# A job list of its own for the fifth of six bodies of a chunked recurrence

### Which function is being tuned?

```python
for t in range(S):
    y[:, :, t] = np.einsum('bhd,bhde->bhe', rt, state)
    Sa = np.einsum('bhde,bhe->bhd', state, at)
    state_decay = state * wt[:, :, None, :] - np.einsum('bhd,bhe->bhde', Sa, bt)
    state = state_decay + np.einsum('bhd,bhe->bhde', vt, kt)
```

### What was edited?

The fifth body is built from a new list LATE in place of STEP. LATE has the same jobs for this body (those for a step beyond the sixth are dropped from STEP by the program). The 15 remaining `sub:1` stand near the front: ten before the first score `st:0:0:0`. `unsplit` follows the first chunk's outputs, and `mj`, `diag` and `mt` stand between the second chunk's `sa`, `st` and `xn`. Fetches of table pieces begin at the front.

```diff
+LATE = """
+fetch:0 sat:0:0:0 ta:1:0:0 sub:1 sub:1 sub:1 sub:1 sat:0:0:1 sa:0:0:1 ta:1:0:1 sub:1 sub:1 sub:1 tb:1:1:3 sa:0:0:0
+ta:1:0:3 ta:1:0:2 sub:1 sub:1 sub:1 st:0:0:0:0 st:0:0:0 akv:1:0:0:0 akv:1:0:0 st:0:0:1:0 st:0:0:1 sub:1 sa:0:0:3
+tb:1:1:2 akv:1:0:1:0 akv:1:0:1 st:0:0:2:0 xn:0:0:0 st:0:0:2 sub:1 halve:0 put:0 fetch:1 st:0:0:3:0 akv:1:0:2:0
+akv:1:0:2 st:0:0:3 sub:1 akv:1:0:3:0 sa:0:0:2 tb:1:1:1 tb:1:1:0 akv:1:0:3 xn:0:0:2 xn:0:0:1 xn:0:0:3 y:0:0:0:0 y:0:0:0
+sub:1 y:0:0:1:0 y:0:0:1 sub:1 tb:1:0:0 tb:1:0:1 y:0:0:2:0 y:0:0:2 xt:0:0:1 halve:1 put:1 fetch:2 tb:1:0:3 sat:0:1:1
+sat:0:1:0 y:0:0:3:0 y:0:0:3 chunk:1:0:0 unsplit:1:0:0 xt:0:0:0 sa:0:1:0 sa:0:1:1 sa:0:1:3 mj:1:0:0 st:0:1:1:0 xn:0:1:0
+st:0:1:1 mj:1:0:1 tb:1:0:2 sa:0:1:2 diag:1:0:0 st:0:1:0:0 st:0:1:3:0 st:0:1:0 mt:1:0:0 st:0:1:2:0 st:0:1:2 mt:1:0:1
+st:0:1:3 xn:0:1:1 xn:0:1:2 xn:0:1:3 y:0:1:0:0 y:0:1:1:0 y:0:1:2:0 y:0:1:1 y:0:1:0 halve:2 put:2 y:0:1:2 y:0:1:3:0
+y:0:1:3 xt:0:1:0 pu:1:0:0 pu:1:1:0 pu:1:0:1 pu:1:1:3 pu:1:1:2 xt:0:1:1 pu:1:0:3 pu:1:0:2 pu:1:1:1 chunk:1:1:0
+"""
...
         return out
 
     order = jobs(START, -1)
-    for g in range(STEPS - 1):
+    for g in range(STEPS - 2):
         order += jobs(STEP, g)
+    order += jobs(LATE, STEPS - 2)
     order += jobs(LAST, STEPS - 1)
```

### What did one profiled run look like?

One profiled execution on the slowest core, in us unless ns is written; L12 is line 12 of the kernel. 1 busy time (PEld: TensorE's weight loads), 2 busy tenths in 40 slices (PEclk: granted clock), 3 DMA queues, 4 the chain that ended last, 5 costly groups with the idle time before them and its releaser, 6 DMA issues.

```text
span 927.4 us, 26341 instructions
## 1 busy us (share of the span) xinstructions
PE 851.2 (92%) x11113; PEld 810.7 (87%) x11113; DVE 609.8 (66%) x1219; ACT 411.9 (44%) x784; POOL 172.2 (19%) x191
## 2 busy tenths in 40 slices
PE   1779989989989989979798999999999999999998
PEld 1669878889879889979797899999999999999998
DVE  8995877877877876543476647757477564775522
ACT  2574337346336346334364255623466234652311
POOL 2350371470371470241000000000000000000000
PEclk9768999998999999979999999999999999999999
DMA  9751475574575573336950010002000020000000
GB/s 314 226 186 48 167 245 165 191 230 149 180 241 168 189 224 105 84 102 216 354 223 0 2 52 22 1 1 74 1 22 1 1 73 1 22 2 1 22 22 22
DMA packets 58677, 100.79 MB, mean 109 GB/s; under 512 B 28529, under 2 KB 40562, under 8 KB 54898
## 3 DMA queue, kind: packets, MB, share of 16 engines
q1 hardware_dynamic: 58562, 99.11, 32.4%
HBM read 76.40 MB, written 22.70 MB: 107 GB/s over the span
## 4 chain that ended last, share of the span: by engine, by line
PE 41%; DVE 9%; ACT 1%; issue 1%; DVEq 0%; ACTq 0%
PE psum L1390 18%; PE psum L1450 10%; PE psum L1416 8%; PE psum L1470 2%; DVE stats L1259 1%; PE psum L1486 1%; DVE res L1269 1%; DVE hid L1205 1%; DVE cv L1282 1%; DVE res L1250 1%; DVE cv L1280 1%; DVE tok L1261 1%; DVE xn L1194 1%; DVE gs L1200 1%; DVE res L1251 1%
## 5 line engine op out<-in xcount | busy, mean ns | idle before, releaser
L1390 PE MATMUL psum<-xn,w 128*128 128x384 f32 x640 | 125.2, 339 | 0.2 <-DVE xn L1194 0.2
L1390 PEld LDWEIGHTS psum<-xn,w 128*128 128x128 f32 x640 | 110.5, 188 | 1.1 <-issue 0.6
L1390 PE MATMUL psum<-xs,w 128*128 128x384 f32 x512 | 95.8, 339 | 5.3 <-PEq L1601 3.1
L1390 PEld LDWEIGHTS psum<-xs,w 128*128 128x128 f32 x512 | 90.1, 191 | 5.8 <-issue 5.8
L1416 PE MATMUL psum<-w,gs 128*128 128x320 f32 x576 | 90.1, 310 | 5.4 <-DVE gs L1200 5.3
L1416 PEld LDWEIGHTS psum<-w,gs 128*128 128x128 f32 x576 | 86.2, 188 | 7.3 <-DVE gs L1200 7.2
L732 PE MATMUL bank<-at,kb 64*64 64x64 f32 x1536 | 52.6, 238 | 32.6 <-DMA xi<-in_xi 19.0
L732 PEld LDWEIGHTS bank<-at,kb 64*64 64x64 f32 x1536 | 47.4, 148 | 36.7 <-DMA xi<-in_xi 19.0
L543 DVE TENSOR_TENSOR inv<-inv,outer 128x31 f32<-128x31 f32 (+15 forms) x186 | 64.9, 349 | 6.4
L445 POOL TENSOR_TENSOR xi<-xi,w_end 40x320 f32<-40x320 f32 x44 | 31.0, 722 | 201.1 <-DVE xi L568 170.0
L1280 DVE SCALAR_TENSOR_TENSOR cv<-hp,conv,cv 128x768 f32<-128x768 f32 x32 | 32.6, 1018 | 51.8 <-ACT cv L1091 51.8
(11 more groups left out here) (129 smaller groups left out, 1670.2 us busy)
## 6 DMA issues: line engine op xcount, KB each, us to landing
kb<-in_kb SPq DMA_DIRECT2D x24, 512.0 KB, 7.7
rt<-in_rt SPq DMA_DIRECT2D x12, 1024.0 KB, 8.2
w_in<-in_tables SPq DMA_DIRECT2D x13, 499.0 KB, 3.6
high_scratch<-w_in SPq DMA_DIRECT2D x13, 499.0 KB, 4.5
low_scratch<-w_in SPq DMA_DIRECT2D x13, 499.0 KB, 3.9
at<-in_a SPq DMA_DIRECT2D x6, 1024.0 KB, 5.1
zt<-in_vt SPq DMA_DIRECT2D x12, 512.0 KB, 8.9
w_in<-in_w SPq DMA_DIRECT2D x18, 260.0 KB, 4.4
```

The source lines that it names most:

```text
L1390: last = mm(ps[bank][:, 0:HALF], a[:, 128 * f:128 * f + 128], y[:, HALF * half:HALF * (half + 1)], start=(i == 0), stop=(i == len(every) - 1))
```

### What were the times without the change?

| what | value |
|---|---|
| median of 3 runs | 935.38 us (931.06 to 938.28) |
| the profiled execution | 929.59 us, span 927.4 us |
| TensorE busy | 851.2 us (92%) |
| VectorE busy | 609.8 us (66%) |
| ScalarE busy | 411.9 us (44%) |
| GpSimd busy | 172.2 us (19%) |
| mean granted TensorE clock | 0.965 of full speed |

### Faster or slower?

Run time went down by 0.85%.

Twenty runs of the changed kernel have a median of 926.88 us (920.33 to 932.24), twenty of the kernel before 934.66 us. The ratio is 0.9915, 95% interval 0.9894 to 0.9937: faster by 0.85%, or 7.9 us (5.9 to 9.9). The forecast was 928.4 us, between 922 and 935.

What follows compares the result with a forecast made beforehand. TensorE was taken to set the pace, busy or waiting for one serial passage. Removing 4.9 us idle and 2.8 us half clock (7.7 us), less 0.7 us of stalls, gave 7 us off 935.4: 928.4 us, range 922 to 935.

Steps and rivals of the forecast that it cites:

- The mechanism: End of the fifth body: merge jobs run while the second chunk's scores, states and outputs fill TensorE; 7 us off.
- Idle time removed: TensorE before the merge product, its second half and the first pu matmuls: 2.62, 1.99 and 0.30 us, 4.9 us removed.
- stalls at the scores and the transposes: Fifth body, ten updates ahead of the first score: 0.7 us of stalls added there and at the inverse transposes.
- Half clock removed: 128 merge matmuls, the next 64 and 16 of pu at clock 0.50: 0.73 + 0.72 + 1.34 = 2.8 us removed.
- Late scores cost little: Fifth body's first score drained about 3.6 us later; six rotating banks absorb most, next use of that bank about 4.5 us later.
- Loads of the tables move along: Table loads hang on the last pu job and the stores, so they move forward and should not eat the gain.

### Why was the prediction right?

The main cause of the 0.85% is that a serial passage at the end of the fifth body is now filled. Before, the inverse chain's last updates, two transposes, the copies and two merge products followed each other with nothing beside them for TensorE, and it idled 2.62, 1.99 and 0.30 us and ran the matmuls behind at a granted clock of 0.50. From the fifth body's first `sat` to that of the last body TensorE took 61.82 us before and takes 55.11 us. The forecast of 7 us off stands beside 6.71 us in this stretch and 7.9 us (5.9 to 9.9) in the timed runs. The mechanism was as forecast; that the sum comes so close is in part luck, since a half-clock term 0.4 us too small and a cost of 0.65 us that was left out nearly cancel.

Point by point:

- **Idle time removed: forecast 4.9 us.** Right as the gross term. 0.41 us before the first merge job (for the transpose) and 0.35 us before two score jobs (for ScalarE's copy into `kb_tok`) are new, so 4.15 us net. These 0.76 us stand beside the 0.7 us that the forecast had put down for stalls at the scores and the transposes.
- **Half clock removed: forecast 2.8 us.** It is 3.17 us, because the forecast left out the `xt` job, 1.07 us instead of 0.69. The clock reads 1.00 through the whole stretch now. A run of the kernel before with matmuls put in whose results nothing uses, so that TensorE was busy ahead of the second merge half, confirmed most of the size: from that half to the last body's `sat` it took 11.69 us instead of 13.69, although a wait before `pu` was 0.39 us longer. The 0.73 us of the first merge half is a loss only together with the wait behind it: with the chain alone at the front that half took 2.21 us instead of 3.13, the wait behind it 2.93 us instead of 1.99, and the second half started 5.1 us after the first all the same. The Trainium skill, page "TensorE: Matmul & The Clock Gate", part "The HAM clock gate", says that the clock has two levels and that a hardware monitor picks one by how busy the engine has recently been; the rows agree, with 0.50 behind the idle passage and 1.00 once it is filled.
- **Late scores cost little: forecast 3.6 us later, and 0.7 us of stalls together with the transposes.** The scores cost nothing: up to the second chunk's `sa` both kernels take 27.84 us, although VectorE takes up the first score 2.8 us later. In two other runs with the same updates at the front it came 3.6 us later and cost nothing either. The margin is thin. In the run with the chain alone at the front it came 5.0 us later, because TensorE had got further ahead of VectorE in the fourth body of that execution, and `xn` waited 1.10 us for its bank. That leaves room for about 3.9 us, just over the 3.6 forecast.
- **Not in the forecast: cutting the scores up.** Between the merge jobs the last 24 score matmuls run as 4, 8, 8 and 4. By the starts of the jobs they take 3.43 us (0.61 + 1.09 + 1.09 + 0.64, the 0.35 us wait left out) where one run of 24 took 2.78 us (392.77 to 395.55): 0.65 us given back. The forecast put this at nothing and gave no reason.
- **Loads of the tables move along: forecast no effect.** Held. With the fetch, split and store of the last table pieces put back the stretch took 55.5 us, the ratio was 0.9936 (0.9901 to 0.9971), and the next stage's first matmuls waited no longer (2.92 against 3.81 us).

The terms close: 4.91 - 0.76 + 3.17 - 0.65 = 6.67 us against 6.71 us measured. That they meet so closely owes something to how they are counted: by the starts of the jobs throughout, the half clock comes to about 3.5 us, and other jobs that were cut up or moved cost about 0.25 us more.

Each part alone yields less. The chain alone at the front left the passage in place and the stretch at 62.07 us (ratio 0.9956, 0.9914 to 0.9998). The alternating merge with the chain's last seven updates directly before the transposes made the first merge job wait 6.02 us, and the ratio was 0.9995 (0.9957 to 1.0033). The chain at the front with early transposes and copies, but the merge in one block behind the outputs, left the stretch at 60.77 us (ratio 0.996, 0.9922 to 0.9999): waits of 0.86, 0.84 and 1.76 us stood in the block and the clock fell to 0.50. So the chain has to end before the second chunk: without that nothing is left. That the merge jobs also have to stand between larger ones is borne out by one execution's stretch and by the median of that run, but its interval overlaps that of the whole change (0.9894 to 0.9937) at the edge.

Three things stay open. The chain alone at the front gained 0.4% in the timed runs with a stretch that is no shorter than before; its profile does not show where that comes from, and its interval reaches almost to nothing. The timed gain is about 1 us above the stretch's, well inside its interval; behind the stretch the changed kernel's profile even has 29.5 us to the next stage's first matmul where that of before has 28.8, and other runs scatter from 28.0 to 29.7, so neither is put down to a cause. And the origin of the unexplained waits between small matmuls was not tried.

### What carries over to other kernels?

A body that has no next body to prepare deserves an order of its own: what filled the waits of its steady form is gone from it, and the wait shows up as serial idle time plus a fall of the clock in the work behind it (here 4.9 and 3.2 us). To move a serial chain forward, find the engine's hole from the trace, and check how late the drains behind it may come before a rotating bank runs out. Moving only the feeder or only the consumer of such a passage can give almost nothing; and it is worth trying small products between large ones, even when all their inputs are ready: here the block of them kept about half of the gain (0.4% against 0.85%, with intervals that overlap a little).

### What did the runs show of the hardware?

TensorE sometimes waits between small matmuls for nothing that the profile shows. With all inputs ready, a block of 128 merge matmuls of 32x32 needed 3.29 us (405.90 to 409.19) with such a wait of 0.86 us in it, and the `mt` matmuls behind it had another of 1.76 us. The block is not the whole condition: in two other runs the same 128 matmuls took 2.21 us with no such wait.

```profile
136.02 1.26 PE L749 MATMUL bank<-inner,gram_m 32*32 32x32 f32 x67
137.97 1.14 PE L749 MATMUL bank<-inner,gram_m 32*32 32x32 f32 x61 [0.70 <-issue]
```

These lines are of the kernel before, in its second body. Such waits are in every profiled execution, and they keep their places in TensorE's order of instructions: this one stands behind the 67th matmul of the same merge block in seven of the eight executions, at 0.70 or 0.97 us. The two waits of the block in the fifth body are 127 matmuls apart (67 and 60), and two in the fourth body of the changed kernel as well. Only their length changes from run to run, and some are absent in some. A fixed place points to how the instructions reach the engine rather than to the data, but no run tried that. Between larger matmuls, jobs of 64 took 1.20 us each with no wait inside; in one of the three runs with this order a wait of 0.20 us stood in one of them.

The granted clock can fall without a long idle time. Before the change it fell behind a wait of 2.62 us. With the chain alone at the front it fell to 0.50 behind one wait of 1.12 us and 2.2 us of small matmuls, and in the run with the merge in one block it fell behind a wait of 0.86 us, as one of 0.84 us began. With the two long waits of the kernel before filled with other matmuls it stayed at 1.00 up to `pu` and then fell, behind waits of 0.59 and 0.68 us. In the changed kernel, with waits of 0.41 and 0.35 us among larger matmuls, it did not. Since its waits are shorter as well as its neighbours larger, the runs do not tell which of the two keeps the clock up.
